# Zero products at the start, two more heads with unsplit q and k, and a new order of the transfers in a windowed attention with four experts

### Which function is being tuned?

```python
# q, k, v: (4, 8, 576, 64) float32; window 128
scores = scale * np.matmul(q, k.transpose(0, 1, 3, 2))
mask = (rel >= 0) & (rel < window)
scores = np.where(mask, scores + bias[None], -1000000000.0)
scores = scores - np.max(scores, axis=-1, keepdims=True)
attn = np.exp(scores)
attn = attn / (np.sum(attn, axis=-1, keepdims=True) + 1e-09)
attn_out = np.matmul(attn, v)
# x: (2304, 512), the heads side by side; w1: (4, 512, 1024); w2: (4, 1024, 512)
p = domain_probs / (domain_probs.sum(-1, keepdims=True) + 1e-09)
for e in range(4):
    h = np.maximum(x @ w1[e], 0.0)
    out += p[:, e:e + 1] * (h @ w2[e])
```

### What was edited?

TensorE multiplies zeros eight times before it waits for the first q and k, and the waits for the identity and the padding move behind the scores of head 0. RAW goes from 2 to 4: heads 2 and 3 also use q and k whole, and their loads bring 64 rows instead of 128. v comes in one transfer of padded data instead of two, so GpSimd sets no padding. On SyncE the load of the reciprocals stands right behind their store, with v ahead of both and all weight chunks behind; at the start the shares and both first v go ahead of the chunks, and the fourth q and k too. VectorE makes the experts' shares in step 1 instead of step 2.

```diff
--- before.py
+++ after.py
@@ -112,11 +112,13 @@
 WHOLE = ALONE - 2
 VBUFS = 2
 
-RAW = 2
+RAW = 4
 QKBUFS = 3
 
-
-def attention_experts(nc, qk, va, vb, dp, w1, w2, out):
+IDLE = 8
+
+
+def attention_experts(nc, qk, va, dp, w1, w2, out):
     ctx = ExitStack()
     with ctx:
         def sem(name):
@@ -227,7 +229,8 @@
         v_in = [sem(f"v_in{i}") for i in range(VBUFS)]
         inv_in = [sem(f"inv_in{i}") for i in range(2)]
         inv_out = [sem(f"inv_out{i}") for i in range(INV_SLOTS)]
-        v_zeroed = sem("v_zeroed")
+        zero_set = sem("zero_set")
+        idle_set = sem("idle_set")
         dist_made = sem("dist_made")
         bias_made = sem("bias_made")
         ident_made = sem("ident_made")
@@ -284,8 +287,7 @@
             return 0 <= n < NHEAD
 
         def v_here(eng, n):
-            eng.wait_ge(v_zeroed, 1 + VBUFS)
-            eng.wait_ge(v_in[n % VBUFS], (n // VBUFS + 1) * 32)
+            eng.wait_ge(v_in[n % VBUFS], (n // VBUFS + 1) * 16)
 
         def hook(j, n, piece):
 
@@ -389,10 +391,8 @@
                     need(sp, o_ready[1], n - VBUFS + 1)
                 else:
                     sp.wait_ge(v_lo_done, n - VBUFS + 1 - WHOLE)
-                sp.dma_start(v_raw[n % VBUFS][:, 0:VCOLS - DH], va[n:n + 1, :, :]
-                             .rearrange("a p c -> (a p) c")).then_inc(v_in[n % VBUFS], 16)
-                sp.dma_start(v_raw[n % VBUFS][0:LASTQ, VCOLS - DH:VCOLS], vb[n:n + 1, :, :]
-                             .rearrange("a p c -> (a p) c")).then_inc(v_in[n % VBUFS], 16)
+                sp.dma_start(v_raw[n % VBUFS][:, :], va[n:n + 1, :, :].rearrange("a p c -> (a p) c"))\
+                  .then_inc(v_in[n % VBUFS], 16)
 
             def load_chunk(c):
                 s = c % STAGES
@@ -463,30 +463,25 @@
 
             for n in range(QKBUFS):
                 load_qk(sp, n)
-            sp.wait_ge(v_zeroed, 1 + VBUFS)
+            sp.dma_start(share[:, :], dp).then_inc(dp_in, 16)
             load_v(0)
+            load_v(1)
+            load_qk(sp, QKBUFS)
             for c in range(STAGES):
                 load_chunk(c)
-            load_qk(sp, QKBUFS)
-            load_v(1)
-            sp.dma_start(share[:, :], dp).then_inc(dp_in, 16)
 
             for j in range(STEPS):
                 for n in range(len(HOOKS[0])):
                     hook(j - 2, n, piece)
                 if j >= ALONE and (j - ALONE) % HEADS == 0:
                     keep_x((j - ALONE) // HEADS)
+                if j > 2 and live(j - 1):
+                    load_v(j - 1)
                 if live(j - 2):
                     store_inv(j - 2)
-                if j > 2 and live(j - 1):
-                    load_v(j - 1)
-                for c in FIRST_CHUNKS.get(j + 1, ()):
-                    if STAGES <= c and c < CHUNKS:
-                        load_chunk(c)
-                if live(j - 2):
                     load_inv(j - 2)
                 for c in FIRST_CHUNKS.get(j + 1, ()):
-                    if c >= CHUNKS:
+                    if STAGES <= c:
                         load_chunk(c)
 
             for j in range(STEPS, STEPS + 2):
@@ -538,10 +533,7 @@
             pool.affine_select(out=dist[:, :], in_=dist[:, :], compare_op=ALU.is_ge, fill=MASKED,
                                base=WINDOW - 1 - P, pattern=[[1, SPAN]], channel_multiplier=-1)\
                 .then_inc(dist_made, 1)
-            pool.memset(zero[:, :], 0.0).then_inc(v_zeroed, 1)
-
-            for i in range(VBUFS):
-                pool.memset(v_raw[i][:, VCOLS - DH:VCOLS], 0.0).then_inc(v_zeroed, 1)
+            pool.memset(zero[:, :], 0.0).then_inc(zero_set, 1)
             pool.memset(ident[:, :], 0.0).then_inc(ident_made, 1)
             pool.wait_ge(ident_made, 1)
             pool.affine_select(out=ident[:, :], in_=ident[:, :], compare_op=ALU.not_equal, fill=1.0,
@@ -566,6 +558,7 @@
 
             def v_split(n):
                 raw = v_raw[n % VBUFS]
+                pool.wait_ge(zero_set, 1)
                 v_here(pool, n)
                 need(pool, o_ready[1], n)
                 pool.tensor_tensor(v_hi[:, :], raw[:, :], zero[:, 0:1].to_broadcast([P, VCOLS]), ALU.add)\
@@ -704,12 +697,10 @@
                     (transposed_whole if j - 2 < WHOLE else transposed_hi)(j - 2)
                 hook(j - 1, 1, piece)
                 hook(j - 1, 2, piece)
-                if live(j + 2) and j + 2 >= max(4, RAW):
+                if live(j + 2) and j + 2 >= RAW:
                     make_q_hi(j + 2)
                 if live(j):
                     exponents(j)
-                if RAW <= j + 2 < 4:
-                    make_q_hi(j + 2)
                 if live(j + 4):
                     load_qk(act, j + 4)
                 for c in FIRST_CHUNKS.get(j, ()):
@@ -847,6 +838,7 @@
                 dve.scalar_tensor_tensor(ps[:, :], y_later[t % 2][:, :], share[:, own:own + 1], ps[:, :],
                                          ALU.mult, ALU.add).then_inc(acc_later[t % 2], 1)
 
+            dve.memset(pt_whole[:, 0:P], 0.0).then_inc(idle_set, 1)
             for i in range(2):
                 dve.memset(sums[i][:, :], 1.0).then_inc(stats_set, 1)
             dve.memset(sums_eps[:, :], 0.0).then_inc(stats_set, 1)
@@ -982,7 +974,7 @@
                 hook(j - 1, 2, piece)
                 for r, k in group_tiles(j - 1):
                     group_lo(r, k)
-                if j == 2:
+                if j == 1:
                     make_shares()
                 if live(j + 1):
                     add_bias(j + 1, 0)
@@ -1186,10 +1178,14 @@
                 if at == FT - 1:
                     last.then_inc(y_later_ready[t % 2], 1)
 
+
+            pe.wait_ge(idle_set, 1)
+            for i in range(IDLE):
+                pe.matmul(bank[5][:, 0:P], pt_whole[:, 0:P], pt_whole[:, 0:P], start=True, stop=True)
+            for b in range(3):
+                scores(0, b)
             pe.wait_ge(ident_made, 2)
             pe.wait_ge(pt_pad_set, 1)
-            for b in range(3):
-                scores(0, b)
             for j in range(STEPS):
                 if live(j + 1):
                     scores(j + 1, 0)
@@ -1280,13 +1276,12 @@
 
     qt, kt = by_head(q, (0, 2, 1)), by_head(k, (0, 2, 1))
     vn = by_head(v, (0, 1, 2))
-    full = (UNITS - 1) * P
+
+    vn = np.pad(vn, ((0, 0), (0, UNITS * P - SEQ), (0, 0)))
     arrays = {
 
         "qk": np.tile(np.concatenate([qt, kt], axis=2), (1, 2, 1)),
-        "va": np.ascontiguousarray(vn[:, :full].reshape(NHEAD, UNITS - 1, P, DH).transpose(0, 2, 1, 3))
-        .reshape(NHEAD, P, full // P * DH),
-        "vb": np.ascontiguousarray(vn[:, full:]),
+        "va": np.ascontiguousarray(vn.reshape(NHEAD, UNITS, P, DH).transpose(0, 2, 1, 3)).reshape(NHEAD, P, VCOLS),
 
         "dp": np.ascontiguousarray(np.asarray(moe_domain_probs).reshape(NTOK // P, P, NEXP).transpose(1, 2, 0))
         .reshape(P, -1),
```

### What did one profiled run look like?

How to read it: one execution, slowest core, us unless ns; L and a number is a source line. 1 busy time by engine, 2 the same in 40 slices (tenths; PEclk the granted TensorE clock), 3 DMA queues, 4 the chain that set the end, 5 groups by cost and what they waited for, 6 DMA issues and landing times.

```text
span 932.2 us, 14772 instructions
## 1 busy us (share of the span) xinstructions
PE 905.5 (97%) x5239; PEld 815.4 (87%) x5239; DVE 536.2 (58%) x1276; ACT 380.4 (41%) x1021; POOL 216.4 (23%) x234
## 2 busy tenths in 40 slices
PE   6889999999999999999999999999999999999998
PEld 5778988989898998989989889899898898998996
DVE  5797877887544526753635836626357367264331
ACT  5586745654422423623405515324155254151320
POOL 4587855554213400000003320000024200000000
PEclk9999999999999999999999999999999999999999
DMA  6476444351132123232124233230332242303102
GB/s 189 152 224 214 146 157 139 113 185 47 50 111 71 35 91 117 76 113 91 46 80 136 89 124 116 90 114 6 120 124 91 96 153 91 114 1 113 57 25 77
DMA packets 58327, 97.47 MB, mean 105 GB/s; under 512 B 8816, under 2 KB 29456, under 8 KB 58256
## 3 DMA queue, kind: packets, MB, share of 16 engines
q1 hardware_dynamic: 54224, 80.03, 26.8%
q10 hardware_dynamic: 4032, 16.52, 5.5%
HBM read 72.85 MB, written 23.67 MB: 104 GB/s over the span
## 4 chain that ended last, share of the span: by engine, by line
PE 84%; DMA 6%; DVE 4%; issue 2%; POOL 2%; SPq 1%; ACT 1%; DVEq 0%; POOLq 0%
PE bank L1184 31%; PE bank L1166 19%; PE bank L1119 11%; PE bank L1128 10%; PE bank L1087 6%; PE bank L1101 4%; DMA stage<-w 4%; PE bank L1066 3%; POOL wc_lo L594 2%; DMA acc_dram<-acc 1%; DMA inv_bc<-inv_dram 1%; SPq L402 1%; ACT w_hi L627 0%; DVE acc L847 0%; DVE probs L894 0%
## 5 line engine op out<-in xcount | busy, mean ns | idle before, releaser
L1166 PE MATMUL bank<-xc_hi,wc_hi 128*128 128x384 f32 x504 | 169.9, 337 | 2.8 <-ACT snap L660 2.1
L1184 PE MATMUL bank<-w_hi,hs_hi 128*128 128x512 f32 x432 | 168.3, 389 | 1.1 <-DVE hs_lo L839 1.1
L1166 PE MATMUL bank<-xc_lo,wc_hi 128*128 128x384 f32 x504 | 168.6, 335 | 0.0
L1166 PE MATMUL bank<-xc_hi,wc_lo 128*128 128x384 f32 x504 | 168.6, 334 | 0.0
L1184 PE MATMUL bank<-w_hi,hs_lo 128*128 128x512 f32 x432 | 168.4, 390 | 0.0
L1184 PE MATMUL bank<-w_lo,hs_hi 128*128 128x512 f32 x432 | 168.3, 390 | 0.0
L660 ACT ACTIVATE snap<-bank 128x384 f32<-128x384 f32 x108 | 52.7, 488 | 228.1 <-PE bank L1166 227.9
L594 POOL TENSOR_TENSOR wc_lo<-stage,wc_hi 128x256 fp32r<-128x256 f32 x36 | 28.2, 811 | 409.0 <-DVE w_sums L796 409.0
L847 DVE SCALAR_TENSOR_TENSOR acc<-bank,share,acc 128x512 f32<-128x512 f32 x54 | 40.5, 749 | 138.7 <-PE bank L1184 138.7
L1166 PEld LDWEIGHTS bank<-xc_hi,wc_hi 128*128 128x128 f32 x504 | 94.6, 188 | 7.3 <-ACT snap L660 4.3
L839 DVE SCALAR_TENSOR_TENSOR hs_lo<-snap,hs_hi 128x384 fp32r<-128x384 f32 x108 | 63.8, 590 | 60.2 <-ACT hs_hi L670 58.5
(11 more groups left out here) (97 smaller groups left out, 1694.8 us busy)
## 6 DMA issues: line engine op xcount, KB each, us to landing
stage<-w SPq DMA_DIRECT2D x128, 128.0 KB, 2.5
qk_raw<-qk ACTq DMA_DIRECT2D x28, 576.0 KB, 4.4
acc_dram<-acc SPq DMA_DIRECT2D x54, 256.0 KB, 2.0
acc<-acc_dram SPq DMA_DIRECT2D x54, 256.0 KB, 2.8
xs<-x_dram SPq DMA_DIRECT2D x16, 768.0 KB, 5.0
inv_bc<-inv_dram SPq DMA_DIRECT2D x32, 144.0 KB, 3.1
x_dram<-x SPq DMA_DIRECT2D x4, 1152.0 KB, 6.1
out<-acc SPq DMA_DIRECT2D x18, 256.0 KB, 2.0
```

Source lines behind the costliest of these rows:

```text
L1166: last = pe.matmul(ps[:, 0:GROUP], wt[:, w], xt[:, at], start=first and k == 0 and m == 0, stop=k == HALF_K - 1 and m == 2, skip_group_che ...
L1184: last = pe.matmul(y_later[t % 2][:, :], ht[:, h], wt[:, f * DM:(f + 1) * DM], start=at == 0 and m == 0, stop=at == FT - 1 and m == 2)
```

### What were the times without the change?

| | before |
|---|---|
| median of 3 runs (lowest to highest) | 935.72 us (934.05 to 938.27) |
| the profiled execution's own time | 934.03 us |
| its span | 932.2 us |
| PE busy | 905.5 us (97%) |
| DVE, ACT, POOL busy | 536.2, 380.4, 216.4 us |
| DMA, mean | 105 GB/s |

### What was expected?

TensorE is busy nearly without a gap late on, so gains must come from the first forty microseconds. Terms 5 + 6 - 2 = 9 us if the clock rises and holds; it took 8 us: 928 us, range 923 to 934.

### Faster or slower?

The edit saved 0.59% of the run time.

The changed kernel takes 931.15 us, the kernel before 934.95 us (medians of 20 executions each, the three named above among them). Without three disturbed executions of the changed kernel (939.3 to 941.9 us) the ratio is 0.9941 with a 95% interval of 0.9917 to 0.9965, 0.6% faster, or 934.95 x 0.0059 = 5.5 us, and with them the means have a ratio of 0.9958. The forecast was 928 us, in 923 to 934.

What follows compares the result with a forecast made beforehand.

Steps and rivals of the forecast that it cites:

- this condition: At the kernel's start, the zeros must bring the higher clock; two whole heads then cost about 4.1 us, half of 8.26.
- The strongest way to no gain: At the start, zeros leave the clock low and two whole heads (3.5 us) eat the load's gain, giving 936 us.
- The other figure for this case: Whole kernel if the zeros don't raise the clock: a gain of 2 to 3 us.
- the 3.5 us: Score products at the low clock: what two more whole heads take back, at about 4.1 against 2.37 us each.
- The first transposes: Behind the first two whole heads: start moves from 16.44 to about 11 us, counted as 4 to 5 us gained.
- ScalarE's exponents: At the first transposes: claimed to pace them once score products are faster, so the gain counts 4 to 5 us.
- rise early and hold: TensorE's clock from the start: 9 us gained if it does this, 2 to 3 us if the zeros don't raise it.
- the forecast 9: Gain summed over the first forty microseconds, 5 + 6 - 2 us, if the clock rises early and holds.
- The load of the reciprocals: Held TensorE until 36.65 us; right behind its store, some 3 instead of 5.26 us and leaving earlier: 2 to 3 us.
- a cost of about 2 us behind a saved split: Heads 2 and 3 whole: take back 2 us at the high clock; head 2's saved split wait is already counted.
- the four steps: Between transposes at 16.44 and 41.78 us: 4.8 us each at the high clock, 19.2 for 25.3, 6 us to gain.
- A shift at the start: From the first forty microseconds: should reach the end whole, because the later chain is almost all TensorE work.

### Why was the prediction right, and where it was off?

**The main cause is the higher clock that the zeros bring at the start.** With the zeros taken out of the changed kernel it took 935.82 us, a ratio of 1.0007 to the kernel before. With the zeros kept and made on 64 rows instead of 128, as long busy, it took 934.27 us, a ratio of 1.0002. With the eight zeros as the change has them the ratio is 0.9941. So the gain needs the zeros, and the prediction put it on this condition. That the zeros would be enough by themselves is not shown: with them and the new order of loads, but q and k whole in two heads as before, the ratio was 0.9989 (0.9959 to 1.0019).

**The strongest way to no gain was that the two whole heads eat the gain of the load at the low clock, which gives 936 us.** Without zeros the kernel took 935.82 us, and its trace has both effects: third transposes 1.39 us later than before, fifth ones 1.12 us earlier. The other figure for this case, 2 to 3 us of gain, left out the 3.5 us that the prediction itself named as the price of the whole heads.

**The first transposes, forecast to move from 16.44 to about 11 us, moved to 11.62 us.** The size was right, the reason given was not. The prediction let ScalarE's exponents set the pace behind the faster products. The chain of waits shows TensorE's own products without a break, 6.86 us for three whole heads, and the transposes right behind them. A whole head costs 2.25 us at 2.4 GHz and 4.15 us at 1.2 GHz (two traces with ten score records each), near the forecast 2.1 and 4.1.

**The clock was forecast to rise early and hold, or not at all, as one thing for all executions.** This is the step that failed, though the time came out in the range. In a trace with the same zeros and two whole heads the score records took 0.41 us each behind them, as before the change; in the trace of the changed kernel they took 0.23 us. The Trainium skill, "TensorE: Matmul & The Clock Gate", Part 1, says that the number of slow products at the start of a kernel is "run-variable". These two traces, with the same work on TensorE up to there, agree that it varies: in one the low clock ends at the first scores, in the other it lasts for all 20 score records and beyond.

**The times of the changed kernel fall into two groups, and what parts them is open.** Ten of seventeen executions took 924.4 to 929.7 us and seven 932.6 to 936.3. Failed zeros are the near reading, and it fits two of the seven: the granted clock on record reads 0.998 to 1.000 in the four traces with a slow start, as its row does not show the low level there, and it is 0.998 in these two (934.74 and 936.31 us). The other five have 0.989 to 0.994. In the 24 executions without zeros or with zeros on 64 rows it is never under 0.995, so these five look more like a clock that rose and fell again for longer. Nor do two groups need working zeros: with zeros on 64 rows there were seven executions at 931.4 to 935.0 us and five at 938.1 to 942.4. No trace of one of the seven was taken. The forecast of 928 us lies near the median of the seventeen, 929.4 us, but that median is a mixture of executions at 924 to 930 and at 933 to 936 us, and the prediction had no such mixture. That it came so near is luck in part.

**Nor did the clock hold.** In the profiled execution it was granted at 0.50 from about 15.7 to 22.5 us, when TensorE had stood idle for 0.76 us and before that had worked on 64 rows. With sixteen zeros it fell as well behind this idle time, from 17.6 to 21.0 us. With the reciprocals' load put back behind v and the weights it stayed at 1.00 behind the same idle time, and the third transposes came at 20.76 instead of 23.83 us. So the fall cost some 3 us of the possible gain in that execution, and it comes in some executions and not in others. Where the clock rose and held to about 62 us (one trace, with four more products in that gap) the span was 921.4 us, 10.8 less than before, for the forecast 9. That kernel's ratio, 0.9953 (0.9925 to 0.9981), does not tell it from the changed one.

**The load of the reciprocals was forecast to bring 2 to 3 us by its place right behind its store.** The times do not show it: with the old order put back into the changed kernel it took 931.72 us, a ratio of 0.9937, no worse than with the new one. The traces show it up to the experts, but not at the place forecast. The wait itself was 1.24 us before and 0.42 us with the old order behind a fast start. It had cost more before because the clock fell behind it: the products with v took 3.31 us there and 1.90 us elsewhere. Of two traces in which the clock held, the one with the old order had the slower steps, 5.5 for 5.1 us, and reached the first expert's product some 2.5 us later, start set apart; at the end 0.7 us were left. One trace each cannot say whether the order causes the slower steps.

**The two further whole heads were taken as a cost of about 2 us behind a saved split.** With two whole heads instead of four the kernel took 933.33 us, a ratio of 0.9989 (0.9959 to 1.0019). They rather help than cost, but the intervals overlap. The cost is not seen where the clock held: the four steps from the first transposes (10.99 us) to the fifth (30.48) took 19.5 us with one of these heads among them, as the forecast had it (19.2 us) before it took 2 us off for them. And they may help by closing the wait for the split, behind which the clock can fall: with two whole heads nine of twelve executions had a mean granted clock of 0.987 to 0.991, with four three of seventeen. That link was not tested.

**A shift at the start was forecast to reach the end whole.** In the profiled pair it did: 7.8 us at the first expert's product, 8.8 us in the span. Over eight traces the time from that product to the end lies between 851.1 and 855.5 us, so such a shift arrives with some 4 us of scatter on it.

### What carries over to other kernels?

Idle time of TensorE while the first data is on its way can be spent on products that nobody reads; here they had to be on all 128 rows. In one trace they had no effect, so such a change is judged by many runs and their spread, never by one trace. Twice as many cost 1.44 us at the start and the kernel took 928.32 us (ratio 0.9929, 0.9902 to 0.9956). When the same products take twice as long in one stretch as in another, look at the clock before looking for a wait. Undo each part of a change alone before a gain is put down to it: here the order of the loads was forecast to bring 2 to 3 us, and the times showed nothing of it. And read the mean granted clock of every execution, not only of the profiled one: it spoke against the first explanation of the slower times.

### What did the runs show of the hardware?

Products on 64 rows did not raise the clock in these runs. In the kernel without zeros TensorE worked on them for 12.36 us with no gap, and every record still took 0.41 us; the same records took 0.22 to 0.23 us once zeros on 128 rows had gone ahead and taken effect. The Trainium skill, "TensorE: Matmul & The Clock Gate", Part 1, sets the clock by how busy the engine has lately been; with the same 3.78 us of zeros on 64 rows and on 128 rows the ratios were 1.0002 and 0.9941, so here busy time alone was not enough, and the measurement decides.

The profile's row of the granted clock does not tell the level at the start. It reads 1.00 in the windows from 4 to 10 us of the kernel with zeros on 64 rows, in which a record takes 0.41 us (window, us, busy of PE, PEclk, DMA share, GB/s):

```profile
8.00:10.00 2.00, 2.00 (x6) 1.00 0.03 7
```

The kernel with sixteen zeros has the same row with ten records in two microseconds:

```profile
8.00:10.00 2.00, 2.00 (x10) 1.00 0.26 30
```

The level there has to be read from the time of known products. In the trace with zeros on 64 rows the row is still at 1.00 for the transposes at 24.05 us, which take 2.16 us. Later the row did agree with the products, in the trace of the changed kernel: 0.50 where the transposes took 2.09 us, 1.00 where they took 1.21. The Trainium skill, "TensorE: Matmul & The Clock Gate", Part 1, "Seeing it yourself", calls the clock events of a trace unreliable on trn2, and these two traces agree for their start.
